# Linear attention on Trainium2: the next batch's gate root moved from chunk 1 to chunk 2, and the steps behind it a chunk later

## What was changed

In batches 1 and 2 the root of unit 2 and the table load behind it move on ScalarE from chunk 1 to chunk 2. Logarithm, excess and exponential of units 0, 1 and 2 move from chunks 1, 2 and 3 to chunks 2, 3 and 4. On VectorE the norm of unit 0 moves from chunk 2 to 3, the written gates of unit 0 from chunk 3 to 4, the norm of unit 1 from chunk 4 to 5. The sum of squares of unit 2 stays in chunk 1.

```diff
@@ scalar engine, main(b)
-                    if b and more and 1 <= c <= UNITS:
-                        if c == 1:
+                    if b and more and 2 <= c <= UNITS + 1:
+                        if c == 2:
                             magnitude(b + 1, UNITS - 1)
                             exp_tables()
-                        ln(b + 1, c - 1)
-                        guess(b + 1, c - 1)
+                        ln(b + 1, c - 2)
+                        guess(b + 1, c - 2)
@@ vector engine, main(b)
                     if b and more:
                         if c == 1:
                             gate_sumsq(b + 1, UNITS - 1)
-                        if c == 2:
+                        if c == 3:
                             norm(b + 1, 0)
-                        if c == 3:
+                        if c == 4:
                             write_w(b + 1, 0)
-                        if c == 4:
+                        if c == 5:
                             norm(b + 1, 1)
```

## What the kernel has to compute

```python
def _attn_ref(q, k, v, a_re, a_im):            # 4 batches, 8 heads, 768 tokens, head size 48
    mag = np.sqrt(a_re * a_re + a_im * a_im)
    scale = np.minimum(mag, 0.999) / (mag + 1e-06)
    a_re_n, a_im_n = (a_re * scale, a_im * scale)
    ...
    for t in range(S):
        ar, ai = (a_re_n[:, :, t, :, None], a_im_n[:, :, t, :, None])
        new_re = ar * S_re - ai * S_im
        new_im = ar * S_im + ai * S_re
        kv = np.einsum('bhd,bhe->bhde', k[:, :, t], v[:, :, t])
        S_re, S_im = (new_re + kv, new_im)
        y[:, :, t] = np.einsum('bhd,bhde->bhe', q[:, :, t], S_re)

def reference(**kwargs):
    attn_out = _attn_ref(**attn_kwargs)
    x = np.ascontiguousarray(attn_out.transpose(0, 2, 1, 3)).reshape(B, S, H * D)
    x = _moe_ref(x=x, **moe_kwargs)
    return _moe2_ref(x=x, **moe2_kwargs)
```

## Where the time went without the edit

| | before |
|---|---|
| median of 3 runs | 787.66 us (787.36 to 790.87) |
| profiled execution | 789.51 us, span 787.4 us |
| TensorE busy | 667.9 us (85%) |
| VectorE busy | 574.5 us (73%) |
| ScalarE busy | 418.3 us (53%) |
| mean granted TensorE clock | 0.961 |

### One profiled run, no edit

How to read it: one execution, slowest core, us unless ns; L and a number is a source line. 1 busy time by engine, 2 the same in 40 slices (tenths; PEclk the granted TensorE clock), 3 DMA queues, 4 the chain that set the end, 5 groups by cost and what they waited for, 6 DMA issues and landing times.

```text
span 787.4 us, 13522 instructions
## 1 busy us (share of the span) xinstructions
PE 667.9 (85%) x5424; PEld 536.1 (68%) x5424; DVE 574.5 (73%) x1131; ACT 418.3 (53%) x754; POOL 0.2 (0%) x4
## 2 busy tenths in 40 slices
PE   0025636898999998999999979999999998999998
PEld 0025525776776776776876768876976788999765
DVE  4999894799998566799998456799997366761431
ACT  7503054643576746533776664534776333654565
POOL 0000000000000000000000000000000000000000
PEclk9999756999999999999999998999999999999999
DMA  8394545510018743410029742500048350000001
GB/s 320 126 231 128 122 120 83 206 56 0 1 37 229 198 132 72 162 40 1 1 81 233 198 114 42 192 9 1 1 113 191 121 119 6 1 1 1 1 21 41
DMA packets 95838, 73.87 MB, mean 94 GB/s; under 512 B 10912, under 2 KB 87968, under 8 KB 95136
## 3 DMA queue, kind: packets, MB, share of 16 engines
q1 hardware_dynamic: 92320, 68.29, 31.9%
q10 hardware_dynamic: 3456, 4.72, 1.6%
HBM read 49.34 MB, written 23.65 MB: 93 GB/s over the span
## 4 chain that ended last, share of the span: by engine, by line
PE 57%; DVE 29%; ACT 6%; issue 5%; DMA 3%; SPq 1%; DVEq 0%; ACTq 0%
PE wide L1563 7%; PE bank L1614 5%; PE wide L1598 5%; PE wide L1544 5%; DVE cv L1093 5%; PE bank L1634 4%; PE wide L1476 4%; PE wide L1411 3%; DVE m L922 3%; PE wide L1423 3%; DVE m L921 2%; DVE heads L1098 2%; PE wide L1542 2%; DVE W L934 2%; PE wide L1486 2%
## 5 line engine op out<-in xcount | busy, mean ns | idle before, releaser
L1476 PE MATMUL wide<-x_hi_lo,win_hi 128*128 128x384 f32 x384 | 108.6, 353 | 1.6 <-DVE x_hi_lo L1055 1.0
L1169 DVE TENSOR_REDUCE nmax<-wide 128x1 f32<-128x768 f32 (+2 forms) x96 | 55.3, 617 | 51.3 <-PE wide L1572 50.8
L1411 PE MATMUL wide<-heads 96*128 96x128 f32 x384 | 56.1, 307 | 24.1 <-DMA heads<-heads_dram 24.1
L1093 DVE SCALAR_TENSOR_TENSOR cv<-h,wconv,cv 128x768 f32<-128x768 f32 x64 | 64.9, 1014 | 15.6 <-ACT cv L628 13.6
L1476 PEld LDWEIGHTS wide<-x_hi_lo,win_hi 128*128 128x128 f32 x384 | 70.7, 189 | 6.0 <-issue 3.1
L1411 PEld LDWEIGHTS wide<-heads 96*128 96x128 f32 x384 | 52.1, 217 | 28.7 <-DMA heads<-heads_dram 24.8
L1486 PE MATMUL wide<-heads,wout 128*128 128x384 f32 x192 | 66.7, 490 | 4.8 <-DVE heads L1098 4.8
L1563 PE MATMUL wide<-attn 64*128 64x512 f32 (+3 forms) x256 | 65.0, 482 | 2.3 <-ACT attn L667 2.3
L621 ACT ACTIVATE h<-wide 128x384 f32<-128x384 f32 x64 | 30.7, 492 | 67.0 <-DVE heads L1098 35.5
L1398 PE MATMUL wide<-ident,heads 96*128 96x96 f32 x160 | 19.3, 271 | 54.7 <-DMA heads<-heads_dram 54.7
L1476 PE MATMUL wide<-x_hi_lo,win_lo 128*128 128x384 f32 x192 | 65.0, 339 | 0.0
(11 more groups left out here) (161 smaller groups left out, 1430.2 us busy)
## 6 DMA issues: line engine op xcount, KB each, us to landing
heads<-heads_dram SPq DMA_DIRECT2D x96, 192.0 KB, 4.2
araw<-a_in SPq DMA_DIRECT2D x12, 768.0 KB, 6.2
araw<-qk_in SPq DMA_DIRECT2D x12, 768.0 KB, 4.9
heads_dram<-m SPq DMA_DIRECT2D x24, 384.0 KB, 3.7
heads_dram<-araw SPq DMA_DIRECT2D x24, 384.0 KB, 4.9
v<-v_in SPq DMA_DIRECT2D x4, 1536.0 KB, 8.2
out_dram<-h ACTq DMA_DIRECT2D x24, 192.0 KB, 2.2
wout<-w_out_t SPq DMA_DIRECT2D x1, 1536.0 KB, 12.1
```

Of the source, the lines that this page charges most:

```text
L1093: STT(cb, hb[:, tap:tap + S], wconv[:, mt, tap:tap + 1], cb, ALU.mult, ALU.add).then_inc(s_c, 1)
L1169: dve.tensor_reduce(nmax[:, t, side:side + 1], slot_scores(t, side), AXX, ALU.max, negate=True).then_inc(s_nm, 1)
L1411: last = MM(low[2 + quad][:, hh * P:(hh + 1) * P], k_of(c, hd), q_of(c, hd), start=True, stop=True)
L1476: last = MM(low[u % 2][:, 0:NT], w[:, k, mt * P:(mt + 1) * P], xs[:, k, n * NT:(n + 1) * NT], start=(k == 0 and part == 0), stop=(k == KT ...
```

## On the chip

Run time went down by 1.5%.

The changed kernel took 777.1 us in the median (775.09 to 777.56, 4 runs), beside 787.51 us (786.57 to 790.87, the three runs above and one more) for the kernel before. The medians differ by 10.4 us or 1.3%; the ratio estimated from the runs is 0.9848 with a 95% interval from 0.9816 to 0.9881, so the kernel is faster by 1.2 to 1.8%, or 9.4 to 14.5 us.

What follows compares the result with a forecast made beforehand. It took the chunk loop's hand-over ring as the bound, with no engine full and ScalarE's in-order queue ending last in chunk 1. 11.5 - 0.6 = 10.9 us saved, a little less for tight fits, gave 777.0 us, range 774.8 to 779.8.

Steps and rivals of the forecast that it cites:

- The sum of the loss: Chunk loop, batches 1 and 2: excess over unhindered chunks of 6.81 us, 4.96 and 6.51 us, together 11.5 us.
- the idle bracket of 3.38 us: Batch 1: TensorE's idle time before the gain products of chunk 3, waiting for ScalarE's copy of k, 3.38 us.
- Where the root went: Chunk 2: root to exponential and the copy of x fill ScalarE until about 302.2, before the copy of k near 302.6.
- strongest way not to get faster: Steps run late in chunk 2, copy of k for chunk 4 waits, VectorE adds 1 us a batch: about 789.5 us.
- The charge for the crowded end: Written gates and a norm before VectorE's last residue of x; most of the norm hides, charged 0.3 us a batch.
- The size by the clock: Chunk loop: part of batch 1's 4.96 us loss lies in slower matmuls after TensorE's idle time; no separate size.

## Looking back

### Why the prediction was right

**The main cause.** In chunk 1 of batches 1 and 2 the kernel before had ScalarE run the root of unit 2 (part of the next batch's gates) and four steps behind it (table load, logarithm, excess, exponential) ahead of two copies that the chunk loop needs. The root waited 4.40 us for a sum of squares that VectorE made late, root and steps took 4.7 us, and the copy of k for chunk 3, which stood behind them, came 3.8 us later than in the changed kernel. TensorE's gain products waited for it, 3.44 us in each batch, and its matmuls after that ran at a lower clock for another 1.52 us in batch 1 and 3.07 us in batch 2: 2 x 3.44 + 1.52 + 3.07 = 11.47 us. The change removed all of this. Beside 788.66 us for the kernel before, ScalarE's moves alone took 778.18 us and VectorE's moves alone 789.34. The wait and the steps had to come together: with only the sum of squares made earlier the kernel took 781.52 us, and with the changed order but root and table load back in chunk 1, where the root waits 4.41 us again, 780.09.

**The sum of the loss.** The loss was forecast as 11.5 us, read from the kernel before as the excess of one chunk's length over that of its neighbour: 4.96 us in batch 1 and 6.51 in batch 2. The changed trace has 6.81 us for that chunk in both batches, as its neighbours, and the rest of the loop, from the transposes of chunk 2 to the first MLP product that needs the last residue of x, is 4.87 and 6.43 us shorter. Reading the whole chunk, and not the idle bracket of 3.38 us alone, was what made the forecast right: two brackets are 6.8 us, and the medians differ by 10.4. That the forecast of 777.0 us met the median of 777.1 so closely is luck: the runs of each kernel spread over 2.5 to 4.3 us, and the loops alone would give 11.30 us where 10.7 were forecast and 10.4 measured.

**Where the root went.** The forecast was that in chunk 2 root to exponential and the copy of x would fill ScalarE until about 0.4 us before the copy of k for chunk 4 was due. ScalarE idled 0.49 us there for the transposes, in both batches. The forecast's strongest way not to get faster was that these steps would run late and the copy of k for chunk 4 would wait as that for chunk 3 had; that half microsecond is what kept it off. The Trainium skill, page "ScalarE: Activation LUTs", section "What ACT_TABLE_LOAD costs", gives about 1283 ns for the load and about 1380 ns of drain for each switch to a different set. The trace agrees on the load (1.28 us), but the root ends 0.02 us before it and the logarithm starts 0.02 us after it; no drain shows between them, and here the measurement decides. By the page's figure, as an estimate, a drain would have made the copy of k for chunk 4 about 0.9 us late (1.38 less the 0.49 to spare).

**The charge for the crowded end.** Written gates and a norm now stand in chunks 4 and 5 on VectorE, ahead of the last residue of x, and the forecast charged 0.3 us a batch for them. In batch 1 TensorE does wait 0.79 us for the last residue of x, where it waited 0.35; but it waits 0.58 us for that of chunk 3, where it waited 0.94, since the written gates no longer stand ahead of it. The net, the excess of the chunk that is gone less what the rest of the loop gained, was 4.96 - 4.87 = 0.09 us in batch 1 and 6.51 - 6.43 = 0.08 in batch 2. This term was about 0.2 us a batch too large, which is below the spread of the medians. VectorE's moves bring nothing: with ScalarE's moves alone the rest of the loop was 0.09 and 0.06 us shorter than with both.

**The size by the clock.** The forecast took the slow matmuls as a consequence of the idle time, so that both would go together. The runs bear this out: in the kernel before, after a stall of 3.38 us, the mean granted clock of the next stretch was 0.73 in batch 1 and 0.58 in batch 2; with the stall cut to 1.10 us, by an earlier sum of squares and no other move, it was 1.00, and after 0.89 us, with the root back in chunk 1, the matmuls took 4.80 us as well. The Trainium skill, page "TensorE: Matmul & The Clock Gate", Part 1, says that a clock gate sets the rate by how busy the engine has been recently; the traces agree in kind, with 0.73 and 0.58 after the long stall and 1.00 after the short one. Batch 2 lost 1.55 us more than batch 1 after a stall of the same length, since its clock was at the lower level (0.50, or 1.2 GHz) in a stretch of 6.40 us and that of batch 1 in one of 3.20. It was so in two kernels (mean clock 0.73 and 0.58 with VectorE's moves alone as well); why the level lasted twice as long no run here settles.

### What to carry to other kernels

On an engine that works in its program's order, as ScalarE does here, look at what stands behind a wait as well as at the wait: the same 4.4 us wait cost 0.9 us a batch with the root, a table load and a copy of x between it and the copy that TensorE needs, and 5 to 6.5 us with three more steps. Put side work behind the hand-over that the loop needs, at a place where its own input is already there, and check that it ends before the next hand-over: here 0.49 us were left. Price a stall by the length of the whole period against an undisturbed neighbour, since the idle bracket leaves out what the slower clock adds.

### What the runs showed of the hardware that was not expected

A stall of TensorE can cost nearly twice its length. 3.44 us of idle time cost 4.96 us in batch 1 and 6.51 in batch 2, since the granted clock stood at 0.50 for part of the matmuls after it; 1.16 us (3.14 from transposes to gain products, less 1.98, with only the sum of squares made earlier) cost 1.13, at a clock of 1.00. The loss is not proportional to the stall.

Batch 0, whose work is the same in all these kernels, moves the start of batch 1 by several microseconds from profile to profile: the transposes of chunk 2 of batch 1 began at 286.08 to 291.08 us in six profiles, one of each kernel. The mean granted clock from 100 to 150 us was 0.76 in the two profiles where they began earliest (286.08 and 286.61), 0.69 and 0.66 in the next two, and 0.60 and 0.63 in the two where they began last (289.63 and 291.08). That the clock moves the start is likely by this, but not shown. The spread is wider than the differences between some of the experiments, so these were read from the length of the loop and not from the medians alone.
